# Fourier transform and feed-forward layer on one core: seven row slots of 128 rows, grouped first stage, and two products of zeros ahead

## The chip, the cores and the metric

The kernel runs on one core of a Trainium2 chip. The metric is the time of one execution on the device in microseconds (us). A profiled execution also gives a span, which is a little shorter than its time.

## The reference

For an input x of 4 batches, 3008 rows and 256 columns, all float32, the reference computes

```python
X = np.fft.fft(x, axis=1)
X = np.fft.fft(X, axis=2)
x = X.real.reshape(12032, 256)
h = x @ w_in                       # 256 x 2048
g = h * (1.0 / (1.0 + np.exp(-h)))
out = g @ w_out                    # 2048 x 256
```

The transform of 3008 points is computed as 47 times 64 points. The transform over the 256 columns is folded into the weights: a fixed table multiplies w_in once, which gives an "even" weight matrix e and an "odd" one o, each 128 x 2048.

## The kernel before

**Work.** TensorE (PE), VectorE (DVE), ScalarE (ACT), GpSimd (POOL) and the DMA queue of SyncE (SP) each have a program of their own, written out by hand. They meet through semaphores only.

**First stage, 47 points.** The input comes in 8 slots a batch (`load_x`, line 203). A slot holds for each row (24 indices times 4 groups, 96 rows; slot 0 has 24 rows more) four sign variants in two parts of 128 columns. `sum_x` (line 338) adds the parts, `even_odd_x` (345) makes sums and differences, `corner_x` (365) makes them once more. In batch 0 there is no corner step: DVE makes sums, PE takes 8 products of 128 columns a slot (`dft47_first`, 421), ACT copies the result (`copy_a_first`, 583), and SP stores it two slots at a time (`store_a_first`, 210). In batches 1 to 3 POOL does the three steps, spread over the loop of the batch before (`SUM_AFTER`, line 57), and PE takes four times two products of 512 columns (`dft47_part`, 408).

**Second stage, 64 points.** SP reads the stored values back turned (`load_a`, 227), PE makes 4 products of 128 columns for an even and an odd half of each of 3 tiles a batch (`dft64_tile`, 442), and ACT and DVE split the result into a high and a low part (`round_uv`, `split_uv`).

**Layers.** A tile takes 16 units. A unit is `layer1` (458), 6 products of 482 or 512 columns, then `make_h` on DVE (700), SiLU on ACT (602), the low part on POOL (`split_g`, 355), and three units later `layer2` (470), 12 products. There are 192 units.

**Weights.** `transform_weights` (497) makes e and o in 8 steps of 2 products of 512 columns; ACT and DVE split each (`round_eo`, `split_eo`). w_out comes in two loads of 1 MB and is split in four parts (`round_wo`, `split_wo`).

**Column 128.** It goes its own way: `dft47_mid` (509), then `dft64_mid` (524), whose 12 products have 4 output rows. Its rows pass through memory and come back broadcast (`store_um`, `load_mid`), and its weight row passes through memory too and comes back as `e_mid`, one value a partition. `make_h` needs both.

**Order at the start.** PE: 8 slots, four odd weight steps, `dft47_mid`, weight step, `dft64_mid` of tile 0, weight step, `dft64_tile` twice, `dft64_mid` of the rest, then layer 1 of units 0, 1 and 2 with the last two weight steps between. DVE: after each of the first units it splits weights, two parts of w_out in a row after unit 2. SP: the x slots, tables, w_in and the stores in between, `load_a`, the row to `w_mid` and back to `e_mid`, `store_um`, w_out. The queue is in order: an instruction that waits holds all behind it. Slot numbers such as `UV_SLOT` name uses of two halves of one PSUM buffer; a half must be freed before the next use but one.

## Time and profile before

| | |
|---|---|
| median of 3 executions | 868.13 us (867.22 to 868.56) |
| profiled execution, its own time | 867.98 us |
| its span | 866.2 us |
| PE busy | 854.1 us, 99% |
| POOL busy | 558.1 us, 64% |
| DVE, ACT busy | 435.1, 435.4 us, 50% each |
| DMA | 46.66 MB |

A float32 product shows as two records of PE, and its cost is read from starts of successive records, since each record is longer than the pace. A unit's products are in a rounded format and take one record each.

### The profile page before, as it was taken

What the parts mean: (1) busy time and instruction counts of PE and PEld (TensorE: products, weight loads), DVE (VectorE), ACT (ScalarE), POOL (GpSimd) and SP (SyncE); (2) the same over time, 40 slices, a digit from 0 to 9 for tenths busy, and PEclk for the clock granted to TensorE, in tenths of its full rate; (3) what the DMA queues carried; (4) which work ended last, traced back from release to release, by engine and by line L of the source; (5) the groups of instructions that cost most, each with busy time, mean ns of one, the idle gap of its engine ahead of it and who ended that gap; (6) DMA issues with size and microseconds to landing.
All of it is one profiled execution on the core that took longest, in us unless ns stands there. A gap on an engine that the chain in (4) does not pass through costs nothing.

```text
span 866.2 us, 11289 instructions
## 1 busy us (share of the span) xinstructions
PE 854.1 (99%) x3912; PEld 704.5 (81%) x3912; DVE 435.1 (50%) x660; ACT 435.4 (50%) x474; POOL 558.1 (64%) x321
## 2 busy tenths in 40 slices
PE   6999999999999999999999999999999999999998
PEld 6578878778888888878888887877888888888886
DVE  5375445455555455445545554545545545455552
ACT  2474554554554554555545446455455445545543
POOL 1169978845566996956555897875555555566563
PEclk9999999999999999999999999999999999999999
DMA  9651120030015103012005212003000101000101
GB/s 272 209 143 55 37 89 6 1 121 25 1 51 131 37 19 93 1 50 73 25 0 140 61 37 81 14 0 121 26 1 26 60 0 45 2 1 11 39 1 49
DMA packets 27410, 46.66 MB, mean 54 GB/s; under 512 B 4900, under 2 KB 15880, under 8 KB 27364
## 3 DMA queue, kind: packets, MB, share of 16 engines
q1 hardware_dynamic: 27365, 46.01, 17.7%
q8 instruction: 34, 0.56, 0.3%
q14 instruction: 11, 0.09, 0.0%
HBM read 27.34 MB, written 18.66 MB: 53 GB/s over the span
## 4 chain that ended last, share of the span: by engine, by line
PE 96%; DVE 2%; issue 1%; DMA 0%; ACT 0%; DVEq 0%; ACTq 0%
PE acc L485 20%; PE acc L491 20%; PE acc L487 20%; PE ring L454 10%; PE ring L455 10%; PE ring L456 10%; PE ring L416 2%; PE ring L449 2%; PE acc L505 1%; PE ring L431 1%; PE ring L432 1%; DMA xin<-x_dev 0%; PE ring L531 0%; DVE wo_lo L693 0%; DVE base L708 0%
## 5 line engine op out<-in xcount | busy, mean ns | idle before, releaser
L360 POOL TENSOR_TENSOR g_lo<-g,g_hi 128x1024 fp32r<-128x1024 f32 (+1 forms) x192 | 454.4, 2367 | 271.9 <-ACT g_hi L610 271.8
L608 ACT ACTIVATE g<-h 128x1024 f32<-128x1024 f32 (+1 forms) x192 | 200.5, 1044 | 384.9 <-DVE h L713 384.7
L708 DVE SCALAR_TENSOR_TENSOR base<-u_mid,e_mid,ring 128x512 f32<-128x512 f32 (+1 forms) x192 | 141.3, 736 | 321.2 <-PE ring L456 321.2
L491 PE MATMUL acc<-g_lo,wo_hi 128*128 128x512 f32 (+1 forms) x768 | 297.2, 387 | 0.0
L485 PE MATMUL acc<-g_hi,wo_hi 128*128 128x512 f32 (+1 forms) x768 | 297.1, 387 | 0.0
L487 PE MATMUL acc<-g_hi,wo_lo 128*128 128x512 f32 (+1 forms) x768 | 297.0, 387 | 0.0
L610 ACT ACTIVATE g_hi<-h 128x1024 fp32r<-128x1024 f32 (+1 forms) x192 | 197.1, 1027 | 0.0
L491 PEld LDWEIGHTS acc<-g_lo,wo_hi 128*128 128x128 f32 x768 | 144.5, 188 | 28.2
L485 PEld LDWEIGHTS acc<-g_hi,wo_hi 128*128 128x128 f32 x768 | 144.7, 188 | 27.8
L487 PEld LDWEIGHTS acc<-g_hi,wo_lo 128*128 128x128 f32 x768 | 144.3, 188 | 27.8
L712 DVE TENSOR_TENSOR h<-base,ring 128x512 f32<-128x512 f32 (+1 forms) x192 | 130.0, 677 | 19.4
L713 DVE TENSOR_TENSOR h<-base,ring 128x512 f32<-128x512 f32 (+1 forms) x192 | 128.5, 670 | 0.0
L454 PE MATMUL ring<-uv_hi,e_hi 128*128 128x512 f32 (+1 forms) x192 | 82.2, 428 | 1.0 <-DVE h L713 0.8
L456 PE MATMUL ring<-uv_lo,e_hi 128*128 128x512 f32 (+1 forms) x192 | 74.4, 388 | 0.0
L455 PE MATMUL ring<-uv_hi,e_lo 128*128 128x512 f32 (+1 forms) x192 | 74.4, 387 | 0.0
L454 PE MATMUL ring<-uv_hi,o_hi 128*128 128x512 f32 (+1 forms) x192 | 74.3, 387 | 0.0
L455 PE MATMUL ring<-uv_hi,o_lo 128*128 128x512 f32 (+1 forms) x192 | 74.3, 387 | 0.0
L456 PE MATMUL ring<-uv_lo,o_hi 128*128 128x512 f32 (+1 forms) x192 | 74.3, 387 | 0.0
L454 PEld LDWEIGHTS ring<-uv_hi,e_hi 128*128 128x128 f32 x192 | 36.2, 189 | 11.3 <-issue 3.9
L693 DVE TENSOR_TENSOR uv_lo<-ring,uv_hi 128x512 fp32r<-128x512 f32 (+1 forms) x24 | 16.3, 681 | 57.1 <-ACT uv_hi L599 57.1
L455 PEld LDWEIGHTS ring<-uv_hi,e_lo 128*128 128x128 f32 x192 | 36.2, 189 | 8.8 <-issue 3.4
L454 PEld LDWEIGHTS ring<-uv_hi,o_hi 128*128 128x128 f32 x192 | 36.2, 189 | 7.1
(50 smaller groups left out, 471.8 us busy)
## 6 DMA issues: line engine op xcount, KB each, us to landing
xin<-x_dev SPq DMA_DIRECT2D x28, 384.0 KB, 5.0
out_t<-out_sb SPq DMA_DIRECT2D x32, 256.0 KB, 2.2
a_in<-a_scr SPq DMA_DIRECT2D x48, 128.0 KB, 2.3
a_scr<-a_out SPq DMA_DIRECT2D x12, 384.0 KB, 3.0
out_t<-out_sb SPq DMA_DIRECT2D x16, 241.0 KB, 3.6
win<-w_in SPq DMA_DIRECT2D x4, 512.0 KB, 5.9
wout<-w_out SPq DMA_DIRECT2D x2, 1024.0 KB, 6.9
u_mid<-mid_rows SPq DMA_DIRECT2D x8, 256.0 KB, 3.9
```

Source lines behind the costliest of these rows:

```text
L360: nc.gpsimd.tensor_tensor(g_lo[r % LAG][:, :, 0:WIDTH[j]], g[:, r % 2, :, 0:WIDTH[j]], g_hi[r % LAG][:, :, 0:WIDTH[j]].bitcast(f32), ALU.s ...
L454: nc.tensor.matmul(dst, w_hi, v_hi, start=start, stop=False)
L455: nc.tensor.matmul(dst, w_lo, v_hi, start=False, stop=False)
L456: return nc.tensor.matmul(dst, w_hi, v_lo, start=False, stop=stop)
L485: nc.tensor.matmul(acc[:, a, 0:WIDTH[j]], wo_hi[:, f, w], g_hi[r % LAG][:, s, 0:WIDTH[j]], start=f == 0, stop=False)
L487: nc.tensor.matmul(acc[:, a, 0:WIDTH[j]], wo_lo[:, f, w], g_hi[r % LAG][:, s, 0:WIDTH[j]], start=False, stop=False)
L491: last = nc.tensor.matmul(acc[:, a, 0:WIDTH[j]], wo_hi[:, f, w], g_lo[r % LAG][:, s, 0:WIDTH[j]], start=False, stop=f == FB - 1)
L608: nc.scalar.activation(g[:, r % 2, :, 0:WIDTH[j]], h[:, r % 2, :, 0:WIDTH[j]], ACT.Silu)
L610: nc.scalar.activation(g_hi[r % LAG][:, :, 0:WIDTH[j]], h[:, r % 2, :, 0:WIDTH[j]], ACT.Silu).then_inc(g_hi_ready, 1)
L708: nc.vector.scalar_tensor_tensor(base[:, r % 2, w], u_mid[j][:, :], e_mid[:, f:f + 1], ring[:, half, 0, w], ALU.mult, ALU.add).then_inc(ba ...
L712: nc.vector.tensor_tensor(h[:, r % 2, 0, w], base[:, r % 2, w], ring[:, half, 1, w], ALU.add)
L713: nc.vector.tensor_tensor(h[:, r % 2, 1, w], base[:, r % 2, w], ring[:, half, 1, w], ALU.subtract).then_inc(freed[half], 1)
```

## The change

A batch has 7 slots of 120 used rows (24 indices times 5 groups), and a slot is loaded as 128 rows, 8 of them zeros, in two pieces of 2 KB a row. In batch 0 slots 0 to 3 go through the first stage singly as before. Slots 4 and 5 go together and slot 6 alone, with the corner step on DVE, so that PE takes 4 products instead of 8. PE first makes two float32 products of 512 columns on a tile that POOL zeroes. `dft47_mid` moves between the last two groups. `dft64_mid` becomes one product of 48 columns and `turn_mid` turns its result with an identity table. The first weight steps, the copies and the splits of w_out are in another order, and two clears of a weight row on POOL are gone. The results of the first stage in batch 0 are stored as rows 0 to 39 in two times two stores, which `load_a` of tile 0 waits for, and rows 40 to 119 in two stores later; DVE waits for these before its first `make_h`. In the loop the second part of the stage has three slots (384 columns), and its jobs stand at units 28 and 29.

```diff
-GROUPS, SLOTS = 4, 8
-ROWS1 = K1 * GROUPS
-ROWS0 = ROWS1 + K1
...
+GROUPS, SLOTS = 5, 7
+ROWS = K1 * GROUPS
+N2_ROWS = GROUPS * SLOTS
+FIRST_ROWS = 2 * PAIRS * GROUPS
...
+PARTS = [(0, 4), (4, SLOTS)]
+FIRST_GROUPS = [(0, 1), (1, 2), (2, 3), (3, 4), (4, 6), (6, 7)]
+FOLDED_BY_PE = 4
+WEIGHTS = [(odd, q) for odd in (1, 0) for q in range(4)]
+WARM_UP = 2
...
-DFT47_AFTER = [18, 19, 30, 31]
+DFT47_AFTER = [18, 19, 28, 29]
...
-AM_SLOT, UM_FIRST_SLOT, UV_SLOT, UM_SLOT = SLOTS, SLOTS + 1, SLOTS + 2, SLOTS + 4
-FIRST_SLOT = SLOTS + 5
+GROUP_SLOT = [0, 1, 2, 3, 4, 6]
+AM_SLOT, UT_SLOT, UM_SLOT, UV_SLOT = 5, 7, 8, 9
+FIRST_SLOT = 11
...
-                if not isinstance(b, int) or b or c >= XBUF:
+                if c >= XBUF:
                     sp.wait_ge(xs_ready, b * SLOTS + c - XBUF + 1)
-                n = ROWS0 if c == 0 else ROWS1
-                sp.dma_start(xin[0:n, c % XBUF], x[b, c, 0:n]).then_inc(x_loaded[c % XBUF], 16)
-            def store_a_first(c):
-                half, _, read, _ = ring_slot(c + 1)
-                sp.wait_ge(freed[1 - half], read)
+                elif not isinstance(b, int):
+                    sp.wait_ge(xs_ready, b * SLOTS)
+                sp.dma_start(xin[:, c % XBUF].rearrange("p (h s) o d -> p h (s o d)", h=2),
+                             x[b, c].rearrange("h p n -> p h n")).then_inc(x_loaded[c % XBUF], 16)
+            def store_a_first(rows, first, end):
+                half, _, read, _ = ring_slot(GROUP_SLOT[[group[1] for group in FIRST_GROUPS].index(end)])
                 sp.wait_ge(freed[half], read)
                 for kind in range(2):
                     dst = a_scr[0, kind].rearrange("k (g i) d -> (k g) i d", g=GROUPS)
-                    sp.dma_start(dst[:, c:c + 2, :], a_first[:, kind, c:c + 2, :]).then_inc(a_stored[kind], 16)
+                    sp.dma_start(dst[rows, first:end, :],
+                                 a_first[rows, kind, first:end, :]).then_inc(a_stored[kind], 16)
             def store_a(b, q, slot):
                 part, kind = q // 2, q % 2
...
-            def load_a(b, j, before=None):
-                stored = (b + 2) * 32
-                if before and j == 0:
-                    stored = sp.snap(stored)
+                dst = a_scr[b, kind].rearrange("k (g i) d -> (k g) i d", g=GROUPS)
+                first, end = PARTS[part]
+                sp.dma_start(dst[:, first:end, :],
...
+            def load_a(b, j, before=None, stored=None):
                 if before:
                     sp.wait_ge(filled, before[3])
-                for kind in range(2 if j == 0 else 0):
-                    sp.wait_ge(a_stored[kind], stored)
+                if stored is not None:
+                    for kind in range(2):
+                        sp.wait_ge(a_stored[kind], stored)
                 for kind in range(2):
                     src = a_scr[b, kind].rearrange("(m h) n d -> h n m d", h=2)
                     for h1 in range(2):
                         row = h1 * N2 + kind * HALF
                         sp.dma_start(a_in[row:row + HALF].rearrange("p m s d -> p m (s d)"),
```

The start of SP's program:

```diff
             load_x(0, 0)
-            sp.dma_start(dft47[:, :, :], dft47_t).then_inc(dft47_loaded, 16)
+            sp.dma_start(dft47[:, 0:4, :], dft47_t[:, 0:4, :]).then_inc(dft47_loaded, 16)
             for c in range(1, SLOTS):
                 load_x(0, c)
-            sp.dma_start(fold[:, :, :, :], fold_t).then_inc(fold_loaded, 16)
             sp.dma_start(xm[:, :, :, :], x_mid).then_inc(xm_loaded, 16)
             sp.dma_start(mid47[:, :, :, :], mid47_t).then_inc(mid47_loaded, 16)
+            sp.dma_start(dft47[:, 4:6, :], dft47_t[:, 4:6, :]).then_inc(dft47_end_loaded, 16)
+            sp.dma_start(fold[:, :, :, :], fold_t).then_inc(fold_loaded, 16)
             load_win(0)
-            store_a_first(0)
             sp.dma_start(dft64[:, :, :], dft64_t).then_inc(dft64_loaded, 16)
+            sp.dma_start(ident[:, :], ident_t).then_inc(ident_loaded, 16)
             load_win(1)
-            store_a_first(2)
+            store_a_first(slice(0, FIRST_ROWS), 0, 4)
             load_win(2)
-            store_a_first(4)
+            store_a_first(slice(0, FIRST_ROWS), 4, SLOTS)
             load_win(3)
-            store_a_first(6)
-            load_a(0, 0)
-            sp.wait_ge(mid_row_ready, 4)
-            sp.dma_start(w_mid.rearrange("(a n) -> a n", a=1),
-                         mid_row[:, :, :].rearrange("a q n -> a (q n)")).then_inc(mid_row_stored, 16)
-            sp.wait_ge(mid_row_stored, 16)
-            sp.dma_start(e_mid[:, :], w_mid.rearrange("(f p) -> p f", p=P),
-                         allow_slow_non_contiguous=True).then_inc(e_mid_loaded, 16)
-            store_um(UM_FIRST_SLOT, slice(0, WIDTH[0]))
             load_wout(0)
+            load_a(0, 0, stored=32)
+            store_um()
+            store_a_first(slice(FIRST_ROWS, ROWS), 0, SLOTS)
             sp.wait_ge(um_stored, 16)
             load_mid(0, 0)
+            store_w_mid()
+            load_e_mid()
             load_wout(1)
-            store_um(UM_SLOT, slice(WIDTH[0], COLS))
-            sp.wait_ge(um_stored, 32)
             load_mid(0, 1)
             load_mid(0, 2)
-            load_a(0, 1, ring_slot(UV_SLOT + 1))
+            load_a(0, 1, ring_slot(UV_SLOT + 1), 48)
```

The folding of x, and POOL's start:

```diff
+        def even_odd_x(eng, ops, b, c, n=1):
+            eng.wait_ge(xs_ready, b * SLOTS + c + n)
+            at, to = slice(c % 2, c % 2 + n), slice(c % 4, c % 4 + n)
+            ops.tensor_tensor(xeo[:, to, 0], xs[:, at, 0:2], xs[:, at, 2:4], ALU.add)
+            ops.tensor_tensor(xeo[:, to, 1], xs[:, at, 0:2], xs[:, at, 2:4], ALU.subtract).then_inc(xeo_ready, n)
+        def corner_x(eng, ops, b, c, n=1):
+            eng.wait_ge(xeo_ready, b * SLOTS + c + n)
+            lo, hi = (xeo[:, c % 4:c % 4 + n, :, i, :].rearrange("p i s d -> p s i d") for i in range(2))
+            ops.tensor_tensor(xc[:, 0:2, c:c + n], lo, hi, ALU.add)
+            ops.tensor_tensor(xc[:, 2:4, c:c + n], lo, hi, ALU.subtract).then_inc(xc_ready, n)
...
-            nc.gpsimd.memset(xin[ROWS1:ROWS0, 1:XBUF], 0.0).then_inc(x_zeroed, 1)
+            nc.gpsimd.memset(base[:, 0, :], 0.0).then_inc(zeroed, 1)
...
-            pool.wait_ge(eo_lo_ready, 4)
-            nc.gpsimd.memset(o_hi[0:1, :].bitcast(f32), 0.0).then_inc(o_row_zero, 1)
-            nc.gpsimd.memset(o_lo[0:1, :].bitcast(f32), 0.0).then_inc(o_row_zero, 1)
```

PE:

```diff
+                first, end = PARTS[part]
                 pe.wait_ge(freed[half], used)
-                pe.wait_ge(xc_ready, (b - 1) * SLOTS + part * (SLOTS // 2) + SLOTS // 2)
+                pe.wait_ge(xc_ready, b * SLOTS + end)
                 for s in range(2):
-                    at = kind * 2 + s
-                    last = nc.tensor.matmul(ring[0:ROWS1, half, s, :], dft47[0:n, at],
-                                            xc[part][0:n, at].rearrange("p i d -> p (i d)"),
+                    last = nc.tensor.matmul(ring[0:ROWS, half, s, 0:(end - first) * P], dft47_table(kind, s, part),
+                                            xc[:, kind * 2 + s, first:end].rearrange("p i d -> p (i d)"),
                                             start=True, stop=True)
...
+            def dft47_first(i):
+                half, used, _, _ = ring_slot(GROUP_SLOT[i])
+                first, end = FIRST_GROUPS[i]
+                n = (end - first) * P
+                if GROUP_SLOT[i] >= 2:
                     pe.wait_ge(freed[half], used)
+                pe.wait_ge(xeo_ready if i < FOLDED_BY_PE else xc_ready, end)
                 for kind in range(2):
                     for s in range(2):
-                        at = kind * 2 + s
-                        dst = ring[0:ROWS1, half, 0, at * P:at * P + P]
-                        nc.tensor.matmul(dst, dft47[0:n, at], xeo[0:n, c % 2, s, 0], start=True, stop=False)
-                        last = nc.tensor.matmul(dst, dft47[0:n, at + 2 * kind], xeo[0:n, c % 2, s, 1],
-                                                start=False, stop=True)
+                        dst = ring[0:ROWS, half, kind, s * n:s * n + n]
+                        table = dft47_table(kind, s, int(first >= PARTS[1][0]))
+                        if i < FOLDED_BY_PE:
+                            nc.tensor.matmul(dst, table, xeo[:, first:end, s, 0], start=True, stop=False)
+                            last = nc.tensor.matmul(dst, dft47[0:ROWS, 2 + s] if kind else table, xeo[:, first:end, s, 1],
+                                                    start=False, stop=True)
+                        else:
+                            last = nc.tensor.matmul(dst, table,
+                                                    xc[:, kind * 2 + s, first:end].rearrange("p i d -> p (i d)"),
+                                                    start=True, stop=True)
...
+            def dft64_mid():
...
+                nc.tensor.matmul(ring[:, half, 0, 0:BATCH * K1 // 2], dft64[:, 0, :],
+                                 am[:, :, :].rearrange("p b k -> p (b k)"), start=True, stop=True).then_inc(filled, 1)
...
+                nc.tensor.matmul(ring[0:BATCH * K1 // 2, half, 0, 0:P], ut[:, :], ident[:, :],
+                                 start=True, stop=True).then_inc(filled, 1)
...
+            pe.wait_ge(zeroed, 1)
+            for _ in range(WARM_UP):
+                nc.tensor.matmul(ring[:, 1, 1, :], base[:, 0, 0:P], base[:, 0, :], start=True, stop=True)
             pe.wait_ge(dft47_loaded, 16)
-            for c in range(SLOTS):
-                half, used, _, _ = ring_slot(c)
-                dft47_first(c, half, used if c >= 2 else None)
+            for i in range(FOLDED_BY_PE):
+                dft47_first(i)
+            pe.wait_ge(dft47_end_loaded, 16)
+            dft47_first(4)
+            dft47_mid(AM_SLOT)
+            dft47_first(5)
             pe.wait_ge(fold_loaded, 16)
-            transform_weights(1, range(4))
-            dft47_mid(AM_SLOT)
-            transform_weights(0, [0])
-            pe.wait_ge(dft64_loaded, 16)
-            half, _, read, _ = ring_slot(AM_SLOT)
-            pe.wait_ge(freed[half], read)
-            dft64_mid(UM_FIRST_SLOT, [0])
-            transform_weights(0, [1])
+            transform_weights(0)
+            dft64_mid()
+            transform_weights(1)
+            turn_mid()
+            transform_weights(2)
+            transform_weights(3)
+            transform_weights(4)
             for parity in range(2):
                 half, used, _, _ = ring_slot(UV_SLOT + parity)
                 dft64_tile(0, parity, half, used, 0)
-            dft64_mid(UM_SLOT, range(1, TILES))
-            pe.wait_ge(o_row_zero, 2)
-            pe.wait_ge(eo_lo_ready, 4 + 1)
+            transform_weights(5)
+            pe.wait_ge(eo_lo_ready, 5)
             for r in range(LAG):
                 half, used, _, _ = ring_slot(FIRST_SLOT + r)
                 layer1(0, r, half, used, ring_slot(UV_SLOT + 1))
                 if r < 2:
-                    transform_weights(0, [2 + r])
+                    transform_weights(6 + r)
```

ACT and DVE:

```diff
+                for kind in range(2):
+                    last = nc.scalar.activation(
+                        a_first[:, kind, first:end].rearrange("p i (s d) -> p s i d", s=2),
+                        ring[0:ROWS, half, kind, 0:(end - first) * DIM].rearrange("p (s i d) -> p s i d", s=2, d=P),
+                        ACT.Copy)
+                last.then_inc(freed[half], 1)
...
+            nc.scalar.activation(ut[0:ROWS, 0:1], dft47[0:ROWS, 0, 0:1], ACT.Silu)
+            for i in range(5):
+                copy_a_first(i)
+            copy_mid(am[:, :, :].rearrange("p b k -> p (b k)"), AM_SLOT)
+            copy_a_first(5)
+            round_eo(0)
+            copy_mid(ut[:, :], UT_SLOT)
+            round_eo(1)
+            copy_mid(um[:, :], UM_SLOT)
+            round_eo(2)
+            round_eo(3)
+            round_wo(0)
+            round_eo(4)
             for parity in range(2):
                 half, _, _, fill = ring_slot(UV_SLOT + parity)
                 round_uv(0, parity, half, fill)
-            copy_um(UM_SLOT, range(1, TILES))
-            round_wo(0)
+            round_wo(1)
+            round_eo(5)
             for r in range(LAG):
+                half, _, read, _ = ring_slot(FIRST_SLOT + r)
                 if r < 2:
-                    round_eo(e_hi, 2 + r, 7 + r)
-                half, _, read, _ = ring_slot(FIRST_SLOT + r)
+                    round_eo(6 + r)
+                if r > 0:
+                    round_wo(1 + r)
                 silu(0, r, half, read)
-                for part in ([1], [2, 3], [])[r]:
-                    round_wo(part)
...
+            for i, (first, end) in enumerate(FIRST_GROUPS):
+                for c in range(first, end):
+                    if c >= 2:
+                        dve.wait_ge(xeo_ready, c - 1)
+                    sum_x(dve, nc.vector, 0, c)
+                if i >= 4:
+                    dve.wait_ge(filled, GROUP_SLOT[end - 5] + 1)
+                even_odd_x(dve, nc.vector, 0, first, end - first)
+                if i >= FOLDED_BY_PE:
+                    corner_x(dve, nc.vector, 0, first, end - first)
+                else:
+                    dve.nop().then_inc(xc_ready, end - first)
+            for t in range(4):
+                split_eo(t)
+            split_wo(0)
+            split_eo(4)
             for parity in range(2):
                 split_uv(0, 0, parity, (UV_SLOT + parity) % 2, 0)
+            split_wo(1)
+            split_eo(5)
             dve.nop().then_inc(acc_read_dve, 2)
             for a in range(2, 4):
                 dve.nop().then_inc(out_stored[a], 16)
+            for kind in range(2):
+                dve.wait_ge(a_stored[kind], 48)
             dve.wait_ge(e_mid_loaded, 16)
             for r in range(LAG):
                 make_h(0, r, (FIRST_SLOT + r) % 2, FIRST_SLOT + r + 1)
                 if r < 2:
-                    split_eo(e_lo, e_hi, 2 + r, 7 + r)
-                    split_wo(r)
-            for part in range(2, WO_PARTS):
-                split_wo(part)
+                    split_eo(6 + r)
+                if r > 0:
+                    split_wo(1 + r)
```

## Rows read from the trace of the kernel before

**Rows 1.** The page: busy time of each engine, and the chain that ended last.

```profile
PE 854.1 (99%) x3912; PEld 704.5 (81%) x3912; DVE 435.1 (50%) x660; ACT 435.4 (50%) x474; POOL 558.1 (64%) x321
...
PE 96%; DVE 2%; issue 1%; DMA 0%; ACT 0%; DVEq 0%; ACTq 0%
```

**Rows 2.** Chain, whole run: one product stage of a later batch.

```profile
115.12 1.72 PE ring L416 x4
```

**Rows 3.** Timeline of the start (start, us, engine, what).

```profile
0.75 2.65 POOL L374 MEMSET xin<- 24x3072 f32 x1 [0.29 <-POOLq L856]
0.76 0.46 SPq L208 DMA_DIRECT2D xin<-x_dev  x1
...
4.90 0.69 DVE L342 TENSOR_TENSOR xs<-xin 120x512 f32<-120x512 f32 x1 [4.90 <-DMA xin<-x_dev]
5.63 0.43 DVE L349 TENSOR_TENSOR xeo<-xs 120x256 f32<-120x256 f32 x1
...
6.53 0.71 PE L431 MATMUL ring<-xeo,dft 120*96 120x128 f32 x2 [6.53 <-DVE xeo L350]
...
16.33 0.59 ACT L585 ACTIVATE a_first<-ring 96x512 f32<-96x512 f32 x1 [1.16 <-PE ring L432]
...
23.12 2.31 PE L505 MATMUL acc<-win,fold 128*128 128x512 f32 x5
```

**Rows 4.** Chain of work, whole run, in order of time (start, us, what).

```profile
11.09 0.43 PE ring L431 x2
11.51 0.41 PE ring L432 x2
```

**Rows 5.** The same chain, 30 to 43 us.

```profile
30.15 0.81 PE ring L520 x32
30.96 1.91 PE acc L505 x4
32.88 0.92 PE ring L531 x8
...
37.96 1.91 PE ring L531 x16
```

**Rows 6.** Windows (each engine's busy us, PEclk, DMA share, GB/s).

```profile
8.00:16.00 8.00, 8.00 (x58) 8.00 (x57) 5.84 (x13) 1.78 (x3) 0.00 (x0) 1.00 1.01 267
...
20.00:26.00 6.00, 6.00 (x38) 4.45 (x37) 0.58 (x2) 2.56 (x5) 0.00 (x0) 1.00 1.05 374
```

**Rows 7.** DMA issues by line, 0 to 45 us (each KB, us to landing).

```profile
a_in<-a_scr SPq DMA_DIRECT2D x4, 128.0 KB, 2.3
...
e_mid<-w_mid SPq DMA_DIRECT2D x1, 8.0 KB, 2.8
```

**Rows 8.** Line 216, the first-stage stores of batch 0: issue to landing.

```profile
DMA to landing us min/median/max: 3.2/4.9/5.6
```

**Rows 9.** Timeline of the vector engine, 40 to 56 us.

```profile
41.50 0.72 DVE L708 SCALAR_TENSOR_TENSOR base<-u_mid,e_mid,ring 128x482 f32<-128x482 f32 x1 [2.71 <-PE ring L456]
...
44.39 1.21 DVE L693 TENSOR_TENSOR wo_lo<-wout,wo_hi 128x1024 fp32r<-128x1024 f32 x1
...
46.84 0.65 DVE L713 TENSOR_TENSOR h<-base,ring 128x482 f32<-128x482 f32 x1
```

**Rows 10.** Timeline of PE, 47 to 64 us.

```profile
47.54 0.48 PE L454 MATMUL ring<-uv_hi,e_hi 128*128 128x482 f32 x1
...
58.03 0.49 PE L454 MATMUL ring<-uv_hi,e_hi 128*128 128x482 f32 x1 [0.82 <-DVE h L713]
...
63.23 0.49 PE L454 MATMUL ring<-uv_hi,e_hi 128*128 128x482 f32 x1
```

**Rows 11.** Timeline of GpSimd, 78 to 92 us.

```profile
81.19 2.32 POOL L360 TENSOR_TENSOR g_lo<-g,g_hi 128x964 fp32r<-128x964 f32 x1
83.42 0.78 POOL L371 TENSOR_TENSOR xc<-xeo 120x256 f32<-120x256 f32 x1
...
84.86 2.28 POOL L360 TENSOR_TENSOR g_lo<-g,g_hi 128x964 fp32r<-128x964 f32 x1
```

More of the change, by code:

```diff
@@ L321, in batch @@
                         store_a(b + 1, q, job_slot(jobs, ("dft47", q), b))
-                    load_a(b + 1, 0, job_slot(jobs, ("odd", 2), b))
+                    load_a(b + 1, 0, job_slot(jobs, ("odd", 2), b), sp.snap(b * 32 + 80))
                 store_out(b, 1)
@@ L628, in round_wo, with copy_mid @@
                 nc.scalar.activation(wo_hi[:, f, :], wout[:, f, :], ACT.Copy).then_inc(wo_hi_ready, 1)
-            def copy_um(slot, tiles):
+            def copy_mid(to, slot):
                 half, _, _, fill = ring_slot(slot)
                 act.wait_ge(filled, fill)
-                for bank, j in enumerate(tiles):
-                    last = nc.scalar.activation(um[:, START[j]:START[j] + WIDTH[j]],
-                                                ring[0:BATCH, half, bank, 0:WIDTH[j]], ACT.Copy)
-                last.then_inc(freed[half], 1)
+                n, cols = to.shape
+                nc.scalar.activation(to, ring[0:n, half, 0, 0:cols], ACT.Copy).then_inc(freed[half], 1)
             act.nop().then_inc(g_hi_ready, SEED)
@@ L803, in tables @@
     k2 = np.arange(N2)
[L804 to L807 removed]
+    even, odd = (tau * (n2[:, None] * k2[None, :] % N2) / N2 for n2 in (np.arange(HALF), np.arange(1, HALF + 1)))
+    u = np.stack([np.cos(even), -np.sin(odd)])
+    v = np.stack([-np.cos(even), -np.sin(odd)])
     for t, sign in ((u, 1), (v, -1)):
         t[0, 0] *= 0.5
[L810 removed]
+        t[1, HALF - 1] = sign * (-1.0) ** k2
     dft64 = np.zeros((2, N2, 2, 2, N2))
```

245 lines of the change are left out of this document (108 added, 137 removed).

## Prediction

> **What bounds the kernel now.** I read the page first. PE is busy 99% of the span and makes 96% of the chain that ended last; DVE and ACT stand at 50%, POOL at 64% [rows 1]. So in the loop only work taken off PE counts. PE loses time to others in two stretches alone: before its first product at 6.53, and in the first units (the wait before 58.03 is on DVE) [rows 3, 10]. Hence I read the start record by record. The first slot lands and DVE starts at 4.90; the first slots run at half pace, one product of 128 columns (two records) in 0.43 us up to 11.5, where a product of 512 later takes 0.86 (two in 1.72), thus 128 columns 0.215 [rows 2 to 4]. The page's granted clock is 1.00 throughout, so the level (1.2 against 2.4 GHz) is read from this pace. PE reaches the weight steps at 23.12 [rows 3]. The profiled execution took 867.98 us for a span of 866.2, 0.15 below the median of the three runs; the sum is made against 867.98. Those runs lie 1.3 us apart, so 0.2% (1.7 us) is about what can be told from no change.
>
> **Part 1: the loop.** Three batches have four product stages each of two products of 512 columns, 1.72 us [rows 2]. In half of them 512 becomes 384: 6 x 0.43 = 2.6 us off a full PE. A product's time goes with its columns, not its rows. The jobs at units 28 and 29 follow the last corner step (unit 24) by four units, where 30 followed unit 27 by three; nobody waits. **-2.6 us.** POOL does 7 slots instead of 8, off the path.
>
> **Part 2: up to the weight steps.** A slot grows from 393 KB (0.49 MB the first) to 524 KB. The loads of x ran at 267 GB/s; the stretch of w_in loads, 128 rows in 2 KB pieces as x is now, ran at 374 [rows 6]. I take 374, since shape and piece are the same, and keep 267 as the other end. By 374 a slot takes 1.40 us instead of 1.84 for the first, so slot 0 lands at 4.4, slot 1 (behind 0.25 MB of table) at 6.4, and the later ones ahead of DVE. DVE needs 0.69 for the sum and 2 x 0.43 for even and odd, about 1.5 a slot [rows 3]: slots 0 to 3 are ready at 5.9, 7.9, 9.4 and 10.9. Then two slots with corners: 2 x 0.69, and four operations of 512 elements at 0.69, 4.1 us, with a wait for slot 5 (its load is issued only after DVE's sum of slot 1) about 15.3. Slot 6 adds 0.69 + 4 x 0.43 = 2.4: 17.7. PE at full pace needs 1.72 a slot: 6.0 to 13.1, idle to 15.3, pair of slots to 17.0, `dft47_mid` 0.8 [rows 5]. ACT must copy the pair (2 x 0.59 [rows 3], as many elements each) before slot 6 gets its half of PSUM: 18.3, and 0.86 later it is 19.2. Before, the same work ended at 23.1 + 0.8 = 23.9. **-4.7 us.** Eight products a slot for four would by itself give only 2.6 of it; the rest is pace and start.
>
> **The products of zeros.** They take 2 x 1.72 at half pace, about 1.3 to 4.7 after a clear of 512 elements (3072 took 2.65 us [rows 3]), and the first slot is ready at 5.9, so they cost nothing; if they started a microsecond late, still nothing. What they buy is bounded from both sides. At best all slots run at full pace. If they do nothing, PE at half pace from 6.0 for another 5.0 us (as 6.53 to 11.5 [rows 3, 4]) ends slot 3 at 15.4, and the pair of slots starts at 15.4 instead of 15.3. So I price them at 0.1 us: DVE's corner work takes their gain. Below nothing: the idle stretch from 13.1 to 15.3 is longer than any that this trace shows after the rise, and if it drops the clock, another 5.0 us at half pace cost 2.5.
>
> **Part 3: column 128.** 0.92 + 1.91 us of products with 4 output rows [rows 5] go; one of 48 columns and one of 128 come, 0.3 together. **-2.5 us** on PE. Without waits layer 1 of unit 0 would start at 19.2 + 6 x 1.72 + 0.3 + 2 x 0.92 (halves of the second stage, eight records each as there) = 31.7. The wait for `am` and `ut` lies behind a weight step each; its cover is 1.72 us against ACT's 1.2.
>
> **Part 4: what the queue decides.** PE doesn't set the first `make_h`; SP's order does, because three things are now on it. (a) `load_a` waits for stores issued after ACT's copy of slot 6 (20.1), at 20.1 to 20.9; stores landed after 3.2 us at the least, 4.9 in the middle [rows 8]: 24. (b) Its four issues take 1.8, its 0.5 MB stand behind 0.5 MB of w_in and 1 MB of w_out: landing near 29.5, where PE comes at 28.2. (c) Behind it go 1.15 MB of late stores (3.1 us at 374 GB/s [rows 6]), u_mid, then the weight row, then `e_mid`, whose issue waits for the row's landing: 28.4 + 3.1 + 0.7 + 1.2 = 33.4, and e_mid itself needs 0.4 + 2.8 [rows 7], 36.4 to 36.6. DVE would be free at 34.5 after its splits. So T, the start of the first `make_h`, is **36.4**, against 41.50 before, when only layer 1 held it [rows 9].
>
> From T on: `make_h`, a weight split and `make_h` again end at T + 4.7. Before it was T + 6.0 (46.84 + 0.65), since a w_out split of 1.21 lay between [rows 9]; two of the four w_out splits are now done earlier. Then layer 1 of unit 3 starts (47.54 before) and unit 6 at 63.23, 15.7 later [rows 10]. In between lie three units of 4.0 (12 products of layer 2 and 6 of layer 1, a third of it) and two halves of the second stage, some 14.3; the 1.4 left are mostly waits on DVE after two w_out splits in a row. With one split between units I leave 0.1: unit 6 starts at T + 4.7 + 14.4 = 55.5. **63.23 - 55.5 = 7.7 us** is the whole gain of the start (parts 2 and 3 are in it; together they are 7.2, T gives the rest and takes it). Removed clears of o's row cost nothing and give nothing: PE waited for DVE there.
>
> **Sum:** 867.98 - 7.7 - 2.6 = **857.7**. Each us of T is a us of time, down to where PE itself reaches layer 1 of unit 3: 31.7 + 3 x 1.33 + 2 x 1.72 = 39.1, which is T = 34.4.
>
> A row first: loads of 96 rows ran at 267 GB/s, the w_in stretch of 128 rows at 374 [rows 6]. The Trainium skill, SBUF — State Buffer, section "Door 1: The DMA port swizzle", has it that rows 0 to 63 lie on eight ports and rows 64 to 127 on the other eight; of 96 rows two thirds would pass one half, which goes with the trace. The Trainium skill, DMA: Bandwidth & Descriptors, section "Why a DMA increments its semaphore by 16 and not by 1", speaks against one step: a transfer runs on the largest number up to 16 of engines that divides its rows, so 120 rows use 15 and the stores of 40 rows only 8. An estimate from that page: 0.24 MB of store on half the engines take 1.3 us instead of 0.65, T goes to 37.1 and the time to 858.4. No row here shows a transfer on eight engines.
>
> **Rivals.**
> - *The queue is quicker, PE full (0.27).* For it: 3.2 and 2.3 us landings [rows 7, 8] are for short transfers and my backlog is an estimate. T is 34.4 or less, unit 6 starts at 39.1 + 14.3 = 53.4, the gain 9.8 + 2.6: 855.6, and 854 if DVE's waits vanish too.
> - *Loads of x stay at 267 GB/s (0.17).* Slot 6 then lands near 17.8, the weight steps start 2.5 us later, all of the queue's work follows by 3 us: T near 39.5, **860.8**. Against it: the 128-row row.
> - *The change doesn't do what it says: the zeros don't lift the clock (within the others).* 857.8, by the working above; its cost only shows if the clock falls in the idle stretch, up to 860.2.
> - *Slower: POOL becomes the bound in the loop (0.02).* During folding POOL runs a g_lo and two folding operations from 81.19 to 84.86, 3.67 us, where a unit of PE takes 4.0 [rows 11]. Folding now reads and writes with wider strides. If each of the two operations of 0.75 rose by more than 0.17, POOL would fall behind in 3 x 21 units; to eat 10.3 us it must be 0.17 more per unit, each at 1.00 us: from there on slower, at 1.1 about 877. Against it: the present ones already write in strides.
>
> **Numbers.** My forecast 0.52, spread 856 to 859.5; the quick queue 0.27, the slow loads 0.17, slower 0.02, and 0.02 for a loss in the first units that eats most of the gain. The range takes the quick queue's lower end and the slow loads' time: 853.9 to 861.0. Faster 0.96, same 0.02, slower 0.02.
>
> **What would show it.** L416's second stages at 1.29 us. PE's products from 6.0 at 0.215 a piece, an idle stretch before the pair of slots, first weight step near 19.2. First `make_h` at 36.4, released by the load of e_mid and not by PE; unit 6 at 55.5. If the first `make_h` follows its layer 1 at once, the quick queue holds; if DVE waits for x beyond slot 1, the slow loads. Wrong is the whole view if PE shows gaps in the loop, or the clock falls after 13 us.

## The result, and the profile after

The change takes **861.25 us** (median of four runs, 860.61 to 863.20) against 867.96 for the kernel before on the same chip: a ratio of 0.993, interval 0.9916 to 0.9943. It is faster by 6.7 us where 10.3 were forecast, and 0.25 us above the upper end of the range (861.0). The sign was right, and so were the places where time is gained; the gain of the start was put too high, because transfers landed later than forecast.

The page of the changed kernel, in its own execution of 863.20 us: header, PE's line and the chain of waits.

```profile
span 861.3 us, 11133 instructions
PE 850.0 (99%) x3848; PEld 701.3 (81%) x3848; DVE 436.8 (51%) x659; ACT 432.5 (50%) x477; POOL 540.5 (63%) x304
PE 94%; DMA 2%; DVE 1%; issue 1%; ACT 1%; SPq 0%; DVEq 0%; ACTq 0%
```

PE is the bound as before [rows 1], with 4.1 us less work. New in the chain are 2% of DMA: by the page's own list, the loads of x at the very start, and `a_in`, the tile that `load_a` fills for the second stage. "The halves" below are the two halves of the second stage of tile 0, sixteen records on `a_in`. "Half pace" means that a product takes twice as long as later in the run. The start on PE and DVE (start, duration, and in brackets the idle time ahead and what ended it):

```profile
1.32 3.78 PE L565 MATMUL ring<-base 128*128 128x512 f32 x4 [1.32 <-POOL base L388]
5.81 0.75 PE L446 MATMUL ring<-xeo,dft 120*120 120x128 f32 x2 [0.71 <-DVE xeo L367]
...
9.77 0.44 PE L447 MATMUL ring<-xeo,dft 120*120 120x128 f32 x2
10.05 0.38 PE L446 MATMUL ring<-xeo,dft 120*120 120x128 f32 x2
...
16.66 1.96 PE L450 MATMUL ring<-xc,dft 120*120 120x256 f32 x8 [1.65 <-DVE xc L374]
...
20.77 1.88 PE L523 MATMUL acc<-win,fold 128*128 128x512 f32 x4
...
27.63 3.70 PE L523 MATMUL acc<-win,fold 128*128 128x512 f32 x8 [0.78 <-DMA win<-w_in]
33.70 3.68 PE L468 MATMUL ring<-dft,a_in 128*128 128x98 f32 x16 [2.37 <-DMA a_in<-a_scr]
```

```profile
4.17 0.69 DVE L359 TENSOR_TENSOR xs<-xin 120x512 f32<-120x512 f32 x1 [4.17 <-DMA xin<-x_dev]
...
7.61 0.69 DVE L359 TENSOR_TENSOR xs<-xin 120x512 f32<-120x512 f32 x1 [1.95 <-DMA xin<-x_dev]
...
15.56 0.95 DVE L374 TENSOR_TENSOR xc<-xeo 120x512 f32<-120x512 f32 x1
16.44 0.95 DVE L359 TENSOR_TENSOR xs<-xin 120x512 f32<-120x512 f32 x1
...
40.72 0.71 DVE L744 SCALAR_TENSOR_TENSOR base<-u_mid,e_mid,ring 128x482 f32<-128x482 f32 x1
```

The first weight step starts at 20.77, where it was 23.12 plus the 0.8 of `dft47_mid` before [rows 3, 5]. Full pace comes at 9.8 and not with the first slot; the profile's granted clock reads 1.00 in this stretch all the same, so here the level is read from the pace. Then a new hole opens: PE stands for 2.37 us until `a_in` lands at 33.7, and the halves take 3.68 us. In the kernel before they took 1.95:

```profile
35.55 1.95 PE L449 MATMUL ring<-dft,a_in 128*128 128x98 f32 x16
```

The windows say why (columns: stretch, its length, busy time and instructions of PE, PEld, DVE, ACT, POOL, granted clock, DMA share, GB/s):

```profile
2.00:8.00 6.00, 5.29 (x14) 2.90 (x13) 1.85 (x4) 0.50 (x2) 0.00 (x0) 1.00 0.96 327
8.00:16.00 8.00, 7.01 (x56) 6.82 (x54) 7.41 (x15) 2.64 (x8) 0.72 (x2) 1.00 0.98 364
...
22.00:24.00 2.00, 2.00 (x8) 0.98 (x6) 0.15 (x1) 1.16 (x3) 0.00 (x0) 1.00 0.51 155
24.00:26.00 2.00, 2.00 (x7) 0.82 (x6) 0.75 (x2) 1.22 (x3) 0.00 (x0) 1.00 0.78 223
26.00:28.00 2.00, 1.22 (x3) 0.32 (x3) 0.48 (x1) 1.07 (x2) 0.00 (x0) 1.00 0.81 231
28.00:30.00 2.00, 2.00 (x6) 0.88 (x5) 0.69 (x1) 0.35 (x1) 0.00 (x0) 1.00 1.05 328
30.00:32.00 2.00, 1.33 (x4) 0.26 (x2) 0.69 (x1) 0.72 (x2) 0.00 (x0) 1.00 1.12 282
32.00:34.00 2.00, 0.30 (x2) 0.30 (x2) 0.38 (x1) 1.47 (x2) 0.00 (x0) 0.94 1.02 400
34.00:36.00 2.00, 2.00 (x11) 2.00 (x11) 1.45 (x2) 0.29 (x2) 0.00 (x0) 0.50 0.50 200
36.00:38.00 2.00, 2.00 (x9) 1.61 (x9) 0.66 (x1) 0.93 (x3) 0.00 (x0) 0.70 0.25 78
```

Behind the hole the granted clock is 0.50, the 1.2 GHz level, for some 3 us. The DMA share is near 1 from 28 to 34: the DMA engines are busy throughout with what SP has issued (the transfers "in the rings", as it is called below), and PE waits for one of these transfers. SP's queue shows what they are (start of the first issue, time of all):

```profile
21.66 0.66 SPq L228 DMA_DIRECT2D a_scr<-a_first  x2
22.36 0.40 SPq L292 DMA_DIRECT2D win<-w_in  x1
22.80 0.84 SPq L277 DMA_DIRECT2D wout<-w_out  x1
24.80 3.09 SPq L250 DMA_DIRECT2D a_in<-a_scr  x4
27.94 0.48 SPq L262 DMA_DIRECT2D mid_rows<-um  x1
28.46 0.89 SPq L228 DMA_DIRECT2D a_scr<-a_first  x2
33.86 0.36 SPq L257 DMA_DIRECT2D u_mid<-mid_rows  x1
34.26 0.29 SPq L266 DMA_DIRECT2D w_mid<-mid_row  x1
37.04 0.38 SPq L271 DMA_DIRECT2D e_mid<-w_mid  x1
```

The store of `um`, 24 KB, lands after 5.9 us, at 33.86, and SP can issue the weight row (`w_mid`, "the row" below) only then; the row lands 2.8 us after its issue, and `e_mid` is issued at 37.04. In this execution the first `make_h` (40.72) has no wait ahead of it: DVE comes to it from its splits, which the slow halves made late. Where the halves run at full pace, it waits for `e_mid` (39.61, below). Last, the end of the start and the stage in the loop that lost a slot:

```profile
61.22 0.48 PE L473 MATMUL ring<-uv_hi,e_hi 128*128 128x482 f32 x1
```

```profile
L428 PE MATMUL ring<-xc,dft 120*120 120x512 f32 x24 | 11.3, 592 | 0.0
L428 PE MATMUL ring<-xc,dft 120*120 120x384 f32 x24 | 8.7, 484 | 0.0
```

Unit 6 starts at 61.22, where it was 63.23 [rows 10]. From there to the end it is 861.3 - 61.2 = 800.1 us, against 866.2 - 63.2 = 803.0 before. So each kernel below, since all leave the loop alone, has two numbers: when unit 6 starts, and 800 us behind it. The profiled execution is the slowest of the four, 2 us over the median. By the same sum a run of 861.25 has unit 6 near 59.3.

### The profile page after: what moved, and what is told of

Same layout as the page of the kernel before. It is cut to its first block, busy times and chain, and to the rows that moved or that the text cites. A ratio compares the mean times of both kernels' runs of the same rounds, so it can differ in the third digit from the quotient of the medians.

```text
span 861.3 us, 11133 instructions
## 1 busy us (share of the span) xinstructions
PE 850.0 (99%) x3848; PEld 701.3 (81%) x3848; DVE 436.8 (51%) x659; ACT 432.5 (50%) x477; POOL 540.5 (63%) x304
## 4 chain that ended last, share of the span: by engine, by line
PE 94%; DMA 2%; DVE 1%; issue 1%; ACT 1%; SPq 0%; DVEq 0%; ACTq 0%
PE acc L504 20%; PE acc L510 20%; PE acc L506 20%; PE ring L473 10%; PE ring L474 10%; PE ring L475 10%; PE ring L468 2%; PE ring L428 2%; DMA xin<-x_dev 1%; DMA a_in<-a_scr 1%; PE acc L523 1%; PE ring L450 0%; DMA a_scr<-a_first 0%; SPq L250 0%; DVE wo_lo L729 0%
```

## The experiments

All are the changed kernel with the edits named. "T" is the start of the first `make_h`. Ratios are to the kernel before.

**The change once more.** No edit.

> The changed kernel once more, as the yardstick for the three beside it. All theories: near 861.3 us. If the idle stretch ahead of the second stage of tile 0 (31.3 to 33.7 in the first profile) makes PE run at half pace afterwards in only some executions, its own executions lie some 2 us apart and a profile without the fall has the 16 records of line 468 in about 1.9 us instead of 3.7.

861.15 (860.17 to 862.85), ratio 0.9923 [0.991, 0.9937]. In its profiled execution (862.71) PE waited 1.84 us for `a_in` and the halves took 3.16 us at a granted clock of 0.50; T was 40.20, unit 6 60.73. The hole isn't a chance of one run. The mean granted clock of each execution tells which ones lost it: of the nine executions of the change in both series, three at 0.998 took 862.71 to 863.20, and six at 0.999 or 1.000 took 860.17 to 861.70.

**128 rows or 120.** `xin[0:ROWS] <- x[0:ROWS]` instead of all 128 rows, eight of which are zeros.

> x is loaded as its 120 used rows instead of 128, all else as in the changed kernel. If the 128 rows carry the faster loads (364 GB/s from 8 to 16 us against 267 before): slower loads, below 330 GB/s in that stretch, slots 1 and 5 later, the pair of slots 0.5 us or more after 16.5, time 861.7 or more. If it is the rows above 96 that do it, whichever their number (rival): 6% fewer bytes, the same rate, slots slightly earlier, 861.0.

868.32 (862.2 to 870.56), ratio 0.9994 [0.9981, 1.0007]: the whole gain is gone. Its windows, and PE at the pair of slots:

```profile
2.00:8.00 6.00, 4.70 (x19) 2.30 (x17) 1.45 (x3) 0.49 (x2) 0.00 (x0) 1.00 0.98 249
8.00:16.00 8.00, 6.07 (x52) 5.55 (x50) 5.05 (x10) 1.97 (x6) 0.00 (x0) 1.00 1.02 232
```

```profile
20.86 3.74 PE L450 MATMUL ring<-xc,dft 120*120 120x256 f32 x8 [4.58 <-DVE xc L374]
```

The same loads run at 232 GB/s instead of 364, 6% fewer bytes notwithstanding; DVE waits for each of the first six slots, and PE stands 4.58 us. So it is the rate of the loads that starts the loss. Much of the 7 us is the clock, though: it reads 0.50 from 20 to 24 and again from 40 to 46, and the pair of slots takes 3.74 us instead of 1.96. Of the eleven executions the one with a mean granted clock of 0.999 took 862.20, the ten at 0.992 to 0.998 took 866.18 to 870.56. This is the forecast's rival of slow loads made real, and dearer than its 3.1 us by the clock, which it had not priced. The Trainium skill, DMA: Bandwidth & Descriptors, "Why a DMA increments its semaphore by 16 and not by 1", would give 120 rows 15 engines of 16, 6% less. The direction agrees; the measured fall, 36%, is larger, and why it is so large stays open.

**Length of the pieces.** The same 128 rows, each in one piece of 4 KB in memory instead of two of 2 KB.

> The change, with each slot's 128 rows in one piece of 4 KB each in memory, instead of two of 2 KB. If the rate of the x loads hangs on the length of the pieces, as a rival to the number of rows, the windows of 2 to 8 and 8 to 16 us move away from 327 and 364 GB/s by over 10% and the slots come at other times; if it is the number of rows that sets it, both stay within 5% and the median is within 0.5 us of 861.2.

336 and 364 GB/s in the two windows, against 327 and 364: the rows set the rate, not the pieces. The time is 863.32 (861.14 to 866.92), ratio 0.9952 [0.9935, 0.9969], 2 us more than expected. The slots came no later (the pair starts at 16.36), but PE waited 3.00 us for `a_in`, until 34.19, and the halves took 3.55 at a granted clock of 0.50. Five of the six executions have a mean granted clock of 0.992 to 0.998 and took 862.84 to 866.92; the one at 1.000 took 861.14, as expected. So the excess goes with the clock; why it fell in more executions here than in the change isn't shown.

**Zeros.** `WARM_UP = 0`.

> The two products of zeros left out. By the prediction their gain is at most 0.1 us: slots 0 to 2 run at half pace until some 5 us after 5.8, slot 3 ends at about 15.4, and the pair of slots waits for VectorE until 16.5 as now; time 861.2. Rival W (the changed kernel lives from them): slot 3 ends beyond 16.5 and everything behind moves with it, 862 to 864.

862.26 (860.91 to 862.99), ratio 0.9931 [0.9917, 0.9944]; half pace lasts to 11.5 instead of 9.8.

```profile
17.03 1.96 PE L450 MATMUL ring<-xc,dft 120*120 120x256 f32 x8 [0.98 <-DVE xc L374]
```

The zeros bring full pace 1.7 us earlier, but PE only stands longer for it: 1.65 us ahead of the pair of slots with them, 0.98 without. DVE releases the pair in both. That it starts at 17.03 instead of 16.66 goes back to slot 1, which landed at 7.97 instead of 7.61; in the runs that keep the zeros and the 128 rows the pair starts anywhere between 16.07 and 17.77. So neither the trace nor the time, whose intervals overlap, shows a gain.

**Rows of the first stores.** `FIRST_ROWS = 48` instead of 40.

> The early stores take rows 0 to 47 instead of 0 to 39, a number of rows that sixteen divides; the late ones rows 48 to 119. If transfers of 40 rows run on half the engines (rival R), the second pair lands 0.6 us or more sooner than the 2.7 us after its issue, and a_in with it: 860.6. If that plays no part: 861.2, the landing as before.

862.74 (861.38 to 865.13), ratio 0.9944 [0.9931, 0.9957]. The stores were issued at 21.46, `load_a` at 24.71, 3.25 behind; with 40 rows 21.66 and 24.80, 3.14. The rival (40 rows on half the engines, landing 0.65 later) isn't seen. The time is 1.5 us above the change's: PE waited 1.91 us for `a_in`, which landed at 32.88 (33.70 and 33.20 in the change's two profiles), and the granted clock behind it was 0.54.

**Step 5 ahead.** PE does weight step 5 while it would wait for `a_in`:

```diff
+            transform_weights(5)
             for parity in range(2):
                 half, used, _, _ = ring_slot(UV_SLOT + parity)
                 dft64_tile(0, parity, half, used, 0)
-            transform_weights(5)
```

> Weight step 5 (1.7 us of products) moved ahead of the two halves of the second stage of tile 0, so that TensorE works while a_in is on its way; the queue is unchanged. Theory Q with the clock: 1.7 of the 2.4 us of waiting are filled and the pace doesn't fall: 859.5 or a little under. If the wait were no bound (rival T, the first make_h waits for e_mid): no change, 861.

861.21 (861.05 to 861.28), ratio 0.9922 [0.9908, 0.9935]: the median of the change and a tenth of its spread. PE doesn't wait for `a_in`, the clock stays at 1.00, the halves take 1.95. Yet T is 39.61:

```profile
39.61 0.72 DVE L744 SCALAR_TENSOR_TENSOR base<-u_mid,e_mid,ring 128x482 f32<-128x482 f32 x1 [0.96 <-DMA e_mid<-w_mid]
```

The chain to `e_mid` waits right behind the hole, and unit 6 starts at 59.40. Filling the hole kept the clock in all five executions and gave nothing to the median.

**A filler.** Step 5's two products twice, once for nothing ahead of the wait.

> The change, with the two products of 512 columns of weight step 5 made twice, once (for nothing) ahead of the wait for a_in and once in their place: the output is the same. If the half pace behind the wait for a_in comes from the idle stretch, the stretch is 0.5 us shorter, the eight products on a_in take 1.9 to 2.1 us in most executions and the spread of the executions becomes under 0.5 us; the median is 860.5 to 861.3, since the chain to e_mid holds the first make_h. If the clock falls for another reason, the products still take 3 us or more.

861.31 (860.18 to 863.14), ratio 0.9929 [0.9916, 0.9942]. The wait is 0.28, the halves take 2.05, the clock is 1.00, T 39.71 (DVE waits 0.64 for `e_mid`), unit 6 at 59.50. That the clock stays up behind the short wait was expected and holds here; that the spread would shrink was not met: it is 3.0 us at mean granted clocks of 0.999 to 1.000, so not all of the spread is the clock's.

**w_out behind a_in.** `load_wout(0)` and `load_a(0, 0)` change places.

> The first half of w_out (1 MB) is queued behind load_a of tile 0 instead of ahead of it; all else as in the changed kernel. Theory Q (the megabyte in front makes a_in land late, at 33.7): a_in lands some 2.7 us earlier, but ScalarE's rounding of w_out stands ahead of its rounding of uv and now waits for the later w_out (32.5 becomes about 34), so that the wait moves from TensorE's input to ScalarE and the time stays within 1 us of 861.3. Rival R (the stores of 40 rows are what is slow): a_in lands no earlier than 33. Rival T (as predicted: the first make_h waits for e_mid): e_mid lands as before, no change.

866.37 (862.86 to 868.37), ratio 0.9978 [0.9966, 0.9991]. `a_in` was in time (halves at 31.09, 1.95 us), but now ACT stood in order before its w_out split:

```profile
35.72 1.06 ACT L668 ACTIVATE wo_hi<-wout 128x1024 fp32r<-128x1024 f32 x1 [5.08 <-DMA wout<-w_out]
```

uv waited behind it, and PE 5.11 us for uv. With that split moved behind uv on ACT and DVE:

> As the kernel before it, and ScalarE's and VectorE's first part of w_out moved behind the two halves of uv. Theory Q: a_in lands at about 31, TensorE waits less than 0.5 us, no fall of the pace, layer 1 of unit 0 starts 2.5 to 4 us earlier than 38.8, and the time falls to about 858.5. Rival R: a_in as late as now, 861 or more. Rival T: the first make_h stays at 40.7 because it waits for e_mid, 861.

862.82 (862.52 to 863.22), ratio 0.9941 [0.9928, 0.9955]. PE waits 0.22 for `a_in` and reaches layer 1 at 34.22, 4.6 earlier than in the change, where 2.5 to 4 were expected; but `um` now lands after 7.7 us, `e_mid` is issued at 37.72, DVE waits 2.20 for it and T is 40.92. The bytes that left `a_in`'s way stand in the way of `um` and so of the row. PE then waits 2.35 us for DVE ahead of unit 2, and its clock falls there instead (0.50 from 44 to 46).

**The weight row first.** `store_w_mid()` ahead of SP's wait for `um`; then with step 5 ahead as well.

> The store of the weight row (w_mid) is issued ahead of the queue's wait for column 128's store instead of behind it; all else as in the changed kernel. Theory E (the first make_h waits for e_mid, whose chain is the order of the queue): the row is issued at about 30.8 instead of 33.8 to 34.3, e_mid lands by 37.5 instead of 39.6 to 40.2. Since TensorE itself brings layer 1 of unit 0 only at 38.1 to 38.8 in the changed kernel, the time falls by no more than 0.5 us in executions whose pace fell, more (to about 860) in those whose pace didn't. Rival M (the bytes in front of the row in the DMA rings set its landing, not its place in the queue's program): e_mid lands within 0.5 us of 39.6 and the time stays at 861.2.

861.71 (861.03 to 864.27), ratio 0.9927 [0.9913, 0.994]. The profiled execution was the 864.27: the clock fell in the idle stretch ahead of the pair of slots, which took 2.68 us instead of 1.96, so it says little of the row. PE waited 2.12 us for `a_in` here too, and the halves took 2.05 at a granted clock of 1.00.

> Both: the row's store ahead of the wait, and weight step 5 ahead of the second stage of tile 0. Theory E: with step 5 ahead alone, e_mid was the last thing that make_h waited for (0.96 us, at 39.61); now VectorE is free at 38.7 and starts there: unit 6 at 58.5 instead of 59.4, time 860.2. Rival M: e_mid as late as before, 861.2.

861.08 (860.36 to 861.59), ratio 0.9918 [0.9905, 0.9932]. SP's queue:

```profile
28.10 0.90 SPq L228 DMA_DIRECT2D a_scr<-a_first  x2
30.47 0.23 SPq L266 DMA_DIRECT2D w_mid<-mid_row  x1
33.45 0.36 SPq L257 DMA_DIRECT2D u_mid<-mid_rows  x1
35.60 0.38 SPq L271 DMA_DIRECT2D e_mid<-w_mid  x1
```

The row is issued 3.2 us earlier than with step 5 alone (33.71) and `e_mid` only 0.9 earlier (36.47): 8 KB took 5.1 us to land. Most of what the earlier place in SP's order gives is lost to what is ahead of the row in the rings. T is 39.06, unit 6 at 59.08.

**Loads ahead of the stores.** w_in's last quarter and w_out's first half issued before SP waits for slot 6; then with both edits above.

> The last w_in load and the first half of w_out are issued ahead of the second pair of stores of rows 0 to 39, whose wait for ScalarE's copy of slot 6 (until 21.6) now holds them; all else as in the changed kernel. Theory H (this wait leaves the rings at 121 to 231 GB/s from 20 to 28 us, and the 1.5 MB issued after it then stand in front of a_in, the late stores and the weight row): weight step 3 no longer waits for w_in (0.8 to 1.0 us), a_in lands near 29 instead of 33.2 to 33.7, TensorE's wait for it is gone, the first make_h starts at 37.5 or earlier instead of 40.2 to 40.7, time about 858. Rival L (a_in is late by its own four issues and its pieces, whatever stands in front): a_in lands after 32, time 861.

861.92 (860.61 to 862.81), ratio 0.9929 [0.9916, 0.9942]. The theory of this run fell: SP issued the stores at 22.75 and `load_a` only at 29.69, since the stores now landed behind the 1.5 MB. `a_in` landed at the same time.

> The same with the weight row's store ahead of the queue's wait for column 128, and weight step 5 ahead of the second stage of tile 0. Theory H: the rings drain early enough for the row's place in the program to count; VectorE's own splits then set the first make_h at about 36.5, time 857.5 or less. Rival L: as now, 861.

861.70 (861.13 to 862.26), ratio 0.993 [0.9917, 0.9942]; `load_a` at 28.67, T 40.14, where DVE waits 2.18 us for `e_mid`.

```profile
30.95 0.89 SPq L228 DMA_DIRECT2D a_scr<-a_first  x2
31.88 0.58 SPq L266 DMA_DIRECT2D w_mid<-mid_row  x1
...
36.66 0.38 SPq L271 DMA_DIRECT2D e_mid<-w_mid  x1
```

Here w_out isn't ahead of the row any more: it had landed when ACT began to split it, at 29.98. The row takes 4.8 us all the same, right behind 1.1 MB of late stores. So w_out is not the only transfer that holds it up. A kernel that leaves most of the late stores out gave no result, so their part isn't measured by itself.

**All of w_out behind e_mid.** Row first, step 5 ahead, both halves of w_out (2 MB) after `load_e_mid()`, its four splits behind the second and third `make_h`.

> The change, with weight step 5 ahead of the products on a_in, the weight row stored before SyncE waits for the mid rows, and both transfers of w_out (2 MB) behind e_mid instead of the first of them (1 MB) ahead of a_in; the four splits of w_out on ScalarE and VectorE follow the first three make_h. The theory (from 22 us on the rings carry too many bytes, and the 1 MB of w_out stands in front of a_in and of the weight row): a_in lands by 31, the weight row lands in under 3 us after its issue at 30.5, e_mid is issued by 33 and the first make_h starts at 36.5 to 37.5 and no longer waits for e_mid. The four splits behind it are 2.4 us more of VectorE and ScalarE than now between the first make_h and unit 6, so unit 6 starts at 57.5 to 60 and the median is 858.5 to 861. The rival (the landing of a small store is slow whatever is in the rings): e_mid is issued at 35 to 36 as before, the first make_h waits for it until 39, unit 6 at 61 or later, 862 or more.

```profile
27.28 0.89 SPq L228 DMA_DIRECT2D a_scr<-a_first  x2
31.53 0.23 SPq L266 DMA_DIRECT2D w_mid<-mid_row  x1
31.81 0.36 SPq L257 DMA_DIRECT2D u_mid<-mid_rows  x1
32.91 0.38 SPq L271 DMA_DIRECT2D e_mid<-w_mid  x1
```

```profile
38.83 0.72 DVE L745 SCALAR_TENSOR_TENSOR base<-u_mid,e_mid,ring 128x482 f32<-128x482 f32 x1 [1.31 <-PE ring L475]
```

The row lands within 1.4 us instead of the 5.1 of the kernel with the same order but w_out ahead, and `e_mid` is issued at 32.91 as the theory of bytes had it, not at 35 to 36. T, at 38.83, follows PE now: its fourth weight step waited 1.24 us for w_in. But the four splits of w_out are paid after T. DVE took 3.59 us for the last two, PE waited 3.24 for DVE until 56.62, the granted clock fell to 0.50 behind that, unit 6 came at 64.19, and the time is 866.19 (864.59 to 868.91), ratio 0.9984 [0.9974, 0.9993]. The 2.4 us put on them were too little.

**w_out between the row and e_mid.** As there, but its first half issued right behind the row and split behind uv.

> The change, with weight step 5 ahead, and the first transfer of w_out issued right behind the store of the weight row (about 30.5 us), its first split behind those of uv. The theory: a_in lands by 31 as where w_out stood behind it before, the weight row has only the late stores in front of it and lands by 33.5, e_mid is issued then and lands by 36.5 to 37.5, and w_out lands by 35; the first make_h starts at 36.5 to 38, unit 6 at 56 to 58.5, the median is 857.5 to 860. The rival (w_out between the row and e_mid holds e_mid up, or w_out's split on ScalarE and VectorE becomes the wait): the first make_h at 39 or later, unit 6 at 59 to 61, 861 to 862.

864.02 (862.49 to 867.87), ratio 0.9962 [0.995, 0.9974]: the expectation's rival came about, and worse than its 861 to 862. `e_mid` was issued at 33.04 and landed after 6.9 us, behind w_out; DVE's w_out split started at 39.63 and T was 42.51.

## Why the prediction was right or wrong

- **Part 1, right.** 592 - 484 = 0.108 us a record, 24 records: 2.6. From unit 6 on it is 2.9 in all (803.0 - 800.1); where the other 0.3 come from isn't shown. POOL stayed at 63% and never held the loop.
- **Part 2, mechanism right, 1.6 us short.** The loads ran at 327 and 364 GB/s, near the 374 taken, and r11 shows that the change depends on it: at 232 to 249 GB/s 7 us go, a good part of them by the clock. Slot 0 came at 4.17 (4.4 said), but slot 1 at 7.61 (6.4 said), and DVE passed each in 1.4. GpSimd's work on `xm`, which I had left out, ran beside DVE from 15.3 to 16.8, where two operations took 0.95 instead of 0.69. About 1.0 us of the delay of DVE is slot 1's and 0.3 of it this. So the pair of slots started at 16.66 (15.3) and the first weight step at 20.77 (19.2).
- **The zeros, price and reason right.** 0.1 said; r7 shows no gain, since DVE releases the pair of slots with and without them. They don't bring full pace from the first slot: half pace lasts to 9.8. The risk priced at 2.5, a clock that falls in the idle stretch, happened in two of the profiled executions with 128 rows (r5 and r14, where the pair took 2.68 and 3.45 us), not in the others.
- **Part 3, right but for 0.2 us.** The two products cost 0.15 and 0.35 us from their start to the next product's (22.49 to 22.64, 24.52 to 24.87) and replace 2.83: 2.3 where 2.5 were said.
- **Part 4, the step that failed.** The forecast had `a_in` at 29.5 and T at 36.4. They came at 33.7 and 40.7, or 39.6 where the clock held. The queue and its order were named right; its landing times were too short. For `a_in`, `load_a` was issued at 24.8 (24 said), its four issues took 3.1 us (1.8 said, and 1.8 measured wherever w_out wasn't issued just ahead of them: r2, r3, r9, r10, r13, r14), and the landing came 5.8 us behind the last of them (3.7 said). For the row, the issue came at 34.3 (32.2 said), since `um` took 5.9 us, and the landing took 2.8 (1.2 said). The forecast let each transfer pass at 374 GB/s behind its neighbours; the windows from 22 to 28 moved 155 to 231 GB/s. Why they move so little stays open: without w_out in them they show 124, 246 and 263 (r13). Four runs (r3, r6, r9, r10) moved transfers past one another, and each time the wait came back at a later one, with T between 39 and 41. Up to `e_mid`, r13 differs from r6 only by w_out and its splits: the row landed in 1.4 us instead of 5.1 and `e_mid` was issued 2.7 us sooner. That w_out in the rings delays the row is thereby shown. That any backlog does is argued from r10 (4.8 us behind the late stores, with w_out landed) and from r13 itself, where the same stores were issued 4.2 us ahead of the row and not 0.9. That w_out may not simply go later is shown by r13's time. No run brought T to the 36.4 of the forecast.
- **A second term I priced in the wrong place.** `a_in`'s lateness makes PE wait, and in some executions the clock falls in that wait: 1.7 us on the halves in the change's profile, 1.2 on the halves and 0.6 on the step behind in r1. The forecast had weighed such a fall only at 13 to 15 us. It goes with the slow executions of the change (three of nine, at a mean clock of 0.998); with the hole filled in r4 the spread is 0.2 us. As the median didn't move, the clock is not what the forecast missed.
- **From T to unit 6:** 20.5 us, where 4.7 + 14.4 were said. PE began layer 1 at 38.79 instead of 31.7, so PE itself set unit 3 (46.33), and it waited 0.71 for DVE until 56.01. Where the halves ran at full pace the stretch took 19.8 to 20.0 us (r4, r6, r10), still 0.7 to 0.9 more than said.
- **Together:** unit 6 at 61.22 against 55.5 said: 4.3 late from T, 1.4 behind it. In a median run it is about 59.3, 3.8 late, and 0.3 comes back in the loop: 857.7 + 3.8 - 0.3 = 861.2, with 861.25 measured.
- **The rivals.** The quick queue (0.27) had its sign wrong. The slow queue, same order and longer landings, wasn't among them, though it is the one that happened; 860.8 for slow loads came near by number only. The eight engines for stores of 40 rows were a slip: the rule that the forecast takes from the Trainium skill (DMA: Bandwidth & Descriptors, "Why a DMA increments its semaphore by 16 and not by 1") gives 40 rows ten, since ten divides them, and the estimate from it then becomes 1.0 us of store instead of 1.3. r12 shows no such delay either way. The 877 us of the slowest rival is a slip too: 63 units of 4.37 us instead of 4.0 add 23 us, about 881; neither touches the forecast.

## What to carry to other kernels

A short store's landing time read in a quiet row doesn't hold behind a backlog: here 8 KB took 1.4 us with little ahead of it and 5.1 us behind w_out. Sum the bytes of the whole stretch before you price it. A small transfer that a chain hangs on (here 8 KB of weights) wants to be issued before the megabyte that nobody needs yet, and the work on that megabyte needs a place of its own afterwards. Work that fills a wait can keep the clock up without moving the median: r4's executions lay 0.2 us apart, those of the change 2.6; a filler that did nothing useful (r16) didn't narrow them.

## What the hardware showed unasked

- 128 rows at 364 GB/s, 120 rows of the same data at 232 to 249, 96 rows at 267 [rows 6]: loading eight rows of zeros was cheaper here than leaving them out.
- Half pace lasts for some time after PE becomes busy: with zeros from 1.3 to 9.8, without them from 5.8 to 11.5.
- The length of one wait doesn't tell whether the clock falls. Waits of 1.84 us (r1), 1.91 (r12), 2.12 (r9), 2.14 (r5), 2.31 (r14), 2.35 (r3, ahead of unit 2), 2.37 (the change) and 4.58 (r11) were followed by granted clocks near 0.5; waits of 2.12 (r5, for `a_in`), 2.15 (r7, r9), 2.16 (r13) and 2.20 (r3, ahead of the pair of slots) were not.
